# Attention output written by column tiles of 32 straight into layer 1's input layout, with r and k turned by the host and layer 2's product turned over

## The chip, the cores and the metric

The kernel runs on one core of one Trainium2 chip. The metric is the device time of one execution in microseconds (us); lower is better. The core has five engines that run their own instruction streams and meet at semaphores: PE (matrix products into PSUM), DVE and ACT (elementwise work, both can read PSUM), POOL (elementwise work on SBUF) and SP, which here only issues DMAs.

## The reference

A linear recurrence with a decaying state ("attention"), and two feed-forward layers on its output, all in float32. B = 4, H = 8, S = 768, D = 48, so 3072 tokens of 384 features.

```
for t in range(S):
    kt, vt, rt = (k[:, :, t], v[:, :, t], r[:, :, t])
    cur = np.einsum('bhd,bhe->bhde', u[None] * kt, vt)
    y[:, :, t] = np.einsum('bhd,bhde->bhe', rt, state + cur)
    state = w[None, :, :, None] * state + np.einsum('bhd,bhe->bhde', kt, vt)
x = y.transpose(0, 2, 1, 3).reshape(B * S, H * D)
x = ((x @ w_a) * (x @ w_b)) @ w_out                  # layer 1, d_ff 1536
h = x @ w_in; out = (h * np.clip(h + 3, 0, 6) / 6) @ w_out2   # layer 2, d_ff 2048
```

## The kernel before

**Layers.** The tokens are cut into six tiles of 512 (128 steps of each of the four batches). Every operand of the two layers is cut into a high and a low part, and each product is three matmuls (`PRODUCTS`). In layer 1, tile t has 12 blocks i of 128 hidden features. For each, PE runs `up1(t, i, 0)` and `up1(t, i, 1)` (9 matmuls of 512 columns each) and `down1(t, i - 2)` (9 more). ACT copies the first product out of PSUM (`first`), DVE multiplies (`product`), ACT and DVE cut the result (`high`, `low`). Layer 2 has 16 blocks per tile: `up2` is 9 matmuls of 512 columns. `down2` has the token block of g as stationary operand and `w_out2` as moving operand, so it is 12 matmuls of 384 columns and leaves tokens on partitions. Its four sums fill the four banks of `acc_ps`.

**Attention.** It is done in 24 chunks q: 128 steps of one batch. Chunks 0 to 3 make up tile 0 and run ahead of layer 1; the chunks of tile t + 1 run between the matmuls of layer 1 on tile t. For a chunk PE turns r and k (`turn`, 8 transposes), DVE scales them by decay tables (`scale`), PE forms the step-by-step weights (`weights`), ACT writes the diagonal of A (`diagonal`, 8 instructions), DVE masks (`mask`), and PE makes the output (`outputs`: the state's part, L503; the increment of the state, L511; the chunk's own part, L517). Two heads share a product: head 2p on partitions 0 to 47, head 2p + 1 on 64 to 111. POOL (`decayed`) makes r k u and the scaled k. The output sits in PSUM in pairs of heads, which is not layer 1's layout of 3 x 128 features. So `copy_x` copies it to `x_att`, SP issues ten DMAs (`move_x`, L314) into `x_cut`, then `x_high` (ACT, L672) and `x_low` (DVE, L847) cut it.

**Order.** All orders are written out by hand. A tile of layer 1 has 36 slots, one after each group of 9 matmuls; `chunk_of(t, slot, phase)` gives the chunk, if any, whose step with this phase falls in this slot (chunks are 7 slots apart, the first at slot 0). Ahead of layer 1 the loops of `tensor_fast`, `scalar_fast`, `vector_fast`, `pool_fast` and `sync_fast` are interleaved. The weights come as pieces of 128 rows through three staging buffers: SP loads (`load_piece`), ACT takes the high part (L223), POOL the low part (L229). Pieces 0 to 7 belong to the time ahead of layer 1, pieces 8 to 29 go with tile 0, one per slot. SP's list is one queue: a DMA behind a waiting one waits too.

## Time and profile before

| | us |
|---|---|
| median of 3 runs | 1024.04 (1023.21 to 1024.15) |
| the profiled execution: its time, its span | 1024.17, 1022.3 |
| ahead of layer 1, up to its first matmul | 65.86 |
| layer 1, tile 0 (first matmul to first matmul of tile 1) | 101.57 |
| layer 2, from its first matmul to the end of the span | 410.8 |

The profile has the start and duration of every instruction of one execution, and names what released each wait. The time of a run is 1.87 us longer than the span of its profile. PE is busy for 976.0 of 1022.3 us, so the time is that of PE's instruction stream and of the holes in it.

### The profile page before, as it was taken

To read this page: it belongs to the slowest core of one execution; us is meant where nothing else is said; L and a number is where in the kernel's file an instruction comes from. 1 tells how busy PE (TensorE), PEld (TensorE's weight loads), DVE (VectorE), ACT (ScalarE), POOL (GpSimd) and SP (SyncE) were. 2 spreads that over 40 slices of the span, in tenths; PEclk is the share of its full clock that TensorE was granted. 3 is DMA by queue.
4 is the path that set the end of the run, shared out by engine and by line. 5 is a ranking of instruction groups with operands and counts; after the bars stand their busy time and mean duration, and the time that the engine had idled before them with its cause. 6 is when DMAs were issued, how large, how long until landed. Compare 5 with 4: busy or idle time off the path is not lost.

```text
span 1022.3 us, 13497 instructions
## 1 busy us (share of the span) xinstructions
PE 976.0 (95%) x5414; PEld 831.4 (81%) x5414; DVE 377.8 (37%) x575; ACT 339.6 (33%) x671; POOL 183.7 (18%) x162
## 2 busy tenths in 40 slices
PE   6549999999999999999999998999999999999998
PEld 4437778888888878888888887999999999999998
DVE  5414633443344244333332223433334333343332
ACT  3314533323333232332322123333333333333333
POOL 4424640111112012000017557000000000000000
PEclk7559999999999999999999998999999999999999
DMA  5433521111221121112022123010010100100000
GB/s 128 94 96 84 136 44 53 41 36 35 54 55 32 43 51 40 36 51 44 11 78 85 55 58 108 1 31 31 1 63 1 32 31 1 63 1 1 31 1 31
DMA packets 105224, 47.69 MB, mean 47 GB/s; under 512 B 80450, under 2 KB 96707, under 8 KB 105155
## 3 DMA queue, kind: packets, MB, share of 16 engines
q1 hardware_dynamic: 100114, 38.10, 15.3%
q10 hardware_dynamic: 5040, 8.65, 2.3%
q8 instruction: 45, 0.74, 0.3%
q14 instruction: 25, 0.20, 0.1%
HBM read 32.57 MB, written 9.44 MB: 41 GB/s over the span
## 4 chain that ended last, share of the span: by engine, by line
PE 87%; issue 3%; ACT 3%; SPq 2%; DVE 2%; DMA 1%; POOL 1%; DVEq 0%; ACTq 0%
PE up_ps L543 26%; PE acc_ps L625 20%; PE up_ps L608 19%; PE acc_ps L555 14%; SPq L314 2%; ACT A L656 2%; PE att_ps L517 2%; PE att_ps L503 2%; PE att_ps L491 1%; PE acc_ps L481 1%; PE att_ps L481 1%; PE acc_ps L511 1%; DMA w_raw<-in_moe_w_out 0%; ACT g_cut L719 0%; DVE tmp L883 0%
## 5 line engine op out<-in xcount | busy, mean ns | idle before, releaser
L543 PE MATMUL up_ps<-x_cut,w_up 128*128 128x512 f32 x1296 | 318.4, 396 | 18.6 <-issue 17.2
L543 PEld LDWEIGHTS up_ps<-x_cut,w_up 128*128 128x128 f32 x1296 | 240.8, 189 | 74.6 <-issue 20.4
L719 ACT ACTIVATE g_cut<-tmp 128x512 fp32r<-128x512 f32 x168 | 106.1, 632 | 240.1 <-DVE tmp L883 167.1
L891 DVE SCALAR_TENSOR_TENSOR g_cut<-tmp,g_cut 128x512 fp32r<-128x512 f32 x168 | 125.2, 745 | 121.7 <-ACT g_cut L719 121.7
L625 PE MATMUL acc_ps<-w_up,g_cut 128*128 128x384 f32 x864 | 164.1, 338 | 0.0
L625 PEld LDWEIGHTS acc_ps<-w_up,g_cut 128*128 128x128 f32 x864 | 154.7, 189 | 6.5
L555 PE MATMUL acc_ps<-g_cut,w_down 128*128 128x512 f32 x648 | 158.7, 392 | 0.0
L555 PEld LDWEIGHTS acc_ps<-g_cut,w_down 128*128 128x128 f32 x648 | 120.5, 188 | 26.3 <-issue 0.9
L885 DVE SCALAR_TENSOR_TENSOR tmp<-tmp,up_ps 128x512 f32<-128x512 f32 x96 | 66.2, 689 | 198.6 <-ACT tmp L713 198.6
L713 ACT ACTIVATE tmp<-up_ps,three 128x512 f32<-128x512 f32 x96 | 66.1, 689 | 186.6 <-PE up_ps L608 182.3
L883 DVE TENSOR_TENSOR tmp<-tmp,up_ps 128x512 f32<-128x512 f32 x72 | 49.4, 687 | 196.0 <-PE up_ps L543 190.9
L608 PE MATMUL up_ps<-x_cut,w_in_first 128*128 128x512 f32 x432 | 109.5, 399 | 3.0 <-DVE tmp L885 3.0
L608 PE MATMUL up_ps<-x_cut,w_up 128*128 128x512 f32 x432 | 107.7, 393 | 0.0
L608 PEld LDWEIGHTS up_ps<-x_cut,w_in_first 128*128 128x128 f32 x432 | 81.4, 191 | 18.8 <-DVE tmp L885 3.4
L608 PEld LDWEIGHTS up_ps<-x_cut,w_up 128*128 128x128 f32 x432 | 80.3, 188 | 14.6
L711 ACT ACTIVATE tmp<-up_ps 128x512 f32<-128x512 f32 x72 | 42.7, 592 | 125.2 <-PE up_ps L543 125.2
L423 POOL TENSOR_TENSOR rku<-kn,u_all 128x384 f32<-128x384 f32 x24 | 25.5, 1061 | 259.2 <-DMA kn<-in_k 143.2
L656 ACT ACTIVATE A<-ident_sb,own 128x128 f32<-128x128 f32 x192 | 58.7, 389 | 26.7 <-DVE own L814 26.7
L625 PE MATMUL acc_ps<-w_down,g_cut 128*128 128x384 f32 x288 | 54.0, 336 | 0.0
L625 PEld LDWEIGHTS acc_ps<-w_down,g_cut 128*128 128x128 f32 x288 | 51.1, 188 | 2.0
L229 POOL TENSOR_TENSOR w_up<-w_raw,w_up 128x512 fp32r<-128x512 f32 (+1 forms) x36 | 43.9, 1227 | 39.5 <-ACT w_up L223 38.0
L820 DVE COPY_PREDICATED A<-causal_sb,att_ps 128x512 f32<-128x512 int32 x44 | 31.4, 735 | 37.9 <-ACT A L656 23.0
(85 smaller groups left out, 552.8 us busy)
## 6 DMA issues: line engine op xcount, KB each, us to landing
w_raw<-in_moe_w_out SPq DMA_DIRECT2D x28, 192.0 KB, 2.4
rn<-in_r SPq DMA_DIRECT2D x24, 192.0 KB, 2.8
kn<-in_k SPq DMA_DIRECT2D x24, 192.0 KB, 3.5
vn<-in_v SPq DMA_DIRECT2D x24, 192.0 KB, 2.6
layer_out_T<-stage ACTq DMA_DIRECT2D x6, 768.0 KB, 3.7
x_cut<-layer_out_T SPq DMA_DIRECT2D x6, 768.0 KB, 4.2
out<-stage ACTq DMA_DIRECT2D x5, 768.0 KB, 3.4
x_cut<-x_att SPq DMA_DIRECT2D x144, 24.0 KB, 1.8
```

Source lines behind the costliest of these rows:

```text
L229: nc.gpsimd.tensor_tensor(out=pieces[m][1](LO), in0=raw_of(m), in1=pieces[m][1](HI).bitcast(F32), op=ALU.subtract).then_inc(s_w_cut, 1)
L543: mm = pe.matmul(up_ps[:, m, :], w_up[:, a, m, c, cols], x_cut[:, t % 2, b, c, :], start=(c == 0 and z == 0), stop=(c == KC - 1 and z == 2))
L555: mm = pe.matmul(acc_ps[:, j, :], w_down[:, a, i, j * P:(j + 1) * P], g_cut[:, (t * N1 + i) % GR, b, :], start=(i == 0 and z == 0), stop=( ...
L608: mm = pe.matmul(up_ps[:, i % 2, :], in2_at(a, c, i), x_cut[:, t % 2, b, c, :], start=(c == 0 and z == 0), stop=(c == KC - 1 and z == 2))
L625: mm = pe.matmul(acc_ps[:, j, 0:DM], g_cut[:, n % GR, a, j * P:(j + 1) * P], wo2_at(b, i), start=(i == 0 and z == 0), stop=(last and z == 2))
L656: ins = nc.scalar.activation(A[:, half, p, :], id_sb[:], ACT.Copy, scale=own[:, q % 2, h:h + 1])
L711: nc.scalar.activation(tmp[:, i % 2, :], src, ACT.Copy).then_inc(s_act1, 1)
L713: nc.scalar.activation(tmp[:, i % 2, :], src, ACT.Relu, bias=three[:, 0:1]).then_inc(s_act1, 1)
L719: nc.scalar.activation(g_cut[:, n % GR, HI, :], tmp[:, n % 2, :], ACT.Copy, scale=1.0 if n < TILES * N1 else 1.0 / 6.0).then_inc(s_gh, 1)
L883: dve.tensor_tensor(out=tm, in0=tm, in1=up_ps[:, 1, :], op=ALU.mult).then_inc(s_g, 1)
L885: dve.scalar_tensor_tensor(out=tm, in0=tm, scalar=6.0, in1=up_ps[:, n % 2, :], op0=ALU.min, op1=ALU.mult).then_inc(s_g, 1)
L891: dve.scalar_tensor_tensor(out=lo, in0=tmp[:, n % 2, :], scalar=1.0 if n < TILES * N1 else 1.0 / 6.0, in1=hi.bitcast(F32), op0=ALU.mult, o ...
```

## The change

The host lays r and k out with features on partitions, in pairs of heads (`rk_turned`), and lays r, k, v and the last 16 columns of v, padded to 32 (`v_rest`), side by side (`natural`). `turn` is gone, and `scale` is one instruction on SBUF, in place. The output is made in tiles of 32 columns of the array: the first 32 features of each head go to partitions 32 (h mod 4) of two column blocks, the last 16 features of a pair of heads to one block of 32. That is layer 1's input layout if the rows of `w_a` and `w_b` are reordered, which the host does. `copy_x`, `x_att` and the ten DMAs are gone; `x_high` and `x_low` read PSUM. A gets two buffers, the banks are assigned anew, the order of the steps changes, and the first chunk's step in a tile moves to slot 6 (`OFFSET`). In layer 2 `down2` has `w_out2` as stationary and g as moving operand (9 matmuls of 512 columns), its sums alternate between `acc_ps` and `att_ps`, and the output leaves turned; the host turns it back.

```diff
+OFFSET = 6
...
-            j, rest = divmod(slot - phase, PERIOD)
+            j, rest = divmod(slot - OFFSET - phase, PERIOD)
...
-        def banks(q):
-            if q < B and q % 2:
-                return up_ps[:, 0], up_ps[:, 1], acc_ps[:, 0]
-            return acc_ps[:, 3], att_ps[:, 0], att_ps[:, 1]
+        def y_bank(q):
+            return acc_ps[:, 0] if q in (0, 2) else att_ps[:, 0]
+
+        def a_banks(q):
+            return (up_ps[:, 0], up_ps[:, 1]) if q in (0, 2) else (att_ps[:, 1], att_ps[:, 2])
+
+        def d_bank(q):
+            if q < B:
+                return acc_ps[:, 1 + q % 2, (q // 2) * NP * D:(q // 2 + 1) * NP * D]
+            return att_ps[:, 1, 0:NP * D]
...
-        def move_x(sp, q):
-            tile = q // B
-            if tile >= 2:
-                sp.wait_ge(s_ub, N1 * (tile - 1))
-            sp.wait_ge(s_xc, q + 1)
-            for h in range(H):
...
-                    sp.dma_start(x_cut[part:part + n, tile % 2, LO, c, cols_of(q)].bitcast(F32),
-                                 x_att[rows, q % 2, h // 2, :]).then_inc(s_xmv[q % 2], 16)
...
+            if 2 <= q < CHUNKS:
+                sp.wait_ge(s_y, q - RING + 1)
+            if q < CHUNKS:
+                sp.dma_start(rkT[0:W2, q % RING], rk_turned[q]).then_inc(s_ld[q % RING], 16)
+
+        def load_natural(sp, q):
+            if 2 <= q < CHUNKS:
+                sp.wait_ge(s_y, q - RING + 1)
+                sp.wait_ge(s_own, q - RING + 1)
+            if q < CHUNKS:
+                sp.dma_start(nat[:, q % RING], natural[q]).then_inc(s_ldn[q % RING], 16)
...
+            load_natural(sp, 0)
             sp.dma_start(causal_sb[:], causal).then_inc(s_const, 16)
-            load_v(sp, 0)
             load_rk(sp, 1)
-            load_v(sp, 1)
+            load_natural(sp, 1)
...
+            for q in range(2, B + 2):
+                load_rk(sp, q)
+                load_natural(sp, q)
+                if q + 3 < EARLY:
+                    load_piece(sp, q + 3)
+            load_piece(sp, EARLY)
             for t in range(TILES - 1):
                 for slot in range(3 * N1):
                     if t == 0 and EARLY + 1 + slot < LAYER1:
                         load_piece(sp, EARLY + 1 + slot)
-                    if (q := chunk_of(t, slot, 2)) is not None:
-                        next_rk(sp, q + RING)
-                    if (q := chunk_of(t, slot, 5)) is not None:
-                        next_v(sp, q + RING)
-                        move_x(sp, q)
+                    if (q := chunk_of(t, slot, 3)) is not None:
+                        load_rk(sp, q + RING)
+                        load_natural(sp, q + RING)
...
+            pool.wait_ge(s_ldn[q % RING], 16 * (q // RING + 1))
+            nc.gpsimd.tensor_tensor(out=r_nat(q), in0=r_nat(q), in1=k_nat(q), op=ALU.mult).then_inc(s_rk, 1)
+            pool.wait_ge(s_rk, q + 1)
+            nc.gpsimd.tensor_tensor(out=r_nat(q), in0=r_nat(q), in1=u_all[:], op=ALU.mult).then_inc(s_rku, 1)
             if has_state(q):
-                if q >= 2:
-                    pool.wait_ge(s_delta, q - 1)
                 pool.wait_ge(s_tab, NP)
-                nc.gpsimd.tensor_tensor(out=k_hat[:, q % 2], in0=kc, in1=tab_s[:], op=ALU.mult).then_inc(s_kh, 1)
+                nc.gpsimd.tensor_tensor(out=k_nat(q), in0=k_nat(q), in1=tab_s[:], op=ALU.mult).then_inc(s_kh, 1)
...
-                    if (q := chunk_of(t, slot, 3)) is not None and q + 1 < CHUNKS:
+                    if (q := chunk_of(t, slot, 0)) is not None and q + 1 < CHUNKS:
                         decayed(pool, q + 1)
...
-        def turn(pe, q):
-            pe.wait_ge(s_ld[q % RING], 32 * (q // RING + 1))
+        def weights(pe, q):
+            pe.wait_ge(s_sc, q + 1)
...
-                for p in range(NP):
-                    flat = src[:, q % RING, 2 * p:2 * p + 2, :].rearrange("t h d -> t (h d)")
-                    mm = pe.transpose(banks(q)[z][0:W2, p * CH:(p + 1) * CH], flat[:, 0:W2], id_sb[:])
-                mm.then_inc(s_rT, 1)
...
+            if last >= 0:
+                pe.wait_ge(s_A, 2 * (last + 1))
+                if q >= B and has_state(last):
+                    pe.wait_ge(s_state, PARTS * (last + 1))
...
         def outputs(pe, q):
-            d_ps, _, y_ps = banks(q)
+            y_ps = y_bank(q)
             earlier = q >= B
-            pe.wait_ge(s_A, 2 * q + 2)
+            place = lambda c: slice(c * CH, (c + 1) * CH)
+            if before(q) >= 0:
+                pe.wait_ge(s_x_cut, before(q) + 1)
...
-                    pe.matmul(y_ps[0:W2, p * CH:(p + 1) * CH], state[0:W2, q % B, p, :], rT[0:W2, q % 2, p, :],
-                              start=(p == 0), stop=False, skip_group_check=True)
-            pe.wait_ge(s_ldv[q % RING], 16 * (q // RING + 1))
+                    part = HP * (p % 2)
+                    pe.matmul(y_ps[part:part + HP, place(p // 2)], state[0:W2, q % B, p, 0:2 * EM],
+                              rkT[0:W2, q % RING, 0, p, :], start=(p < 2), stop=False, skip_group_check=True)
...
+                        mm = pe.matmul(d_bank(q)[rows, p * D:(p + 1) * D], k_nat(q)[:, 2 * p + half, :],
+                                       v_nat(q)[:, 2 * p + half, :], start=True, stop=True, skip_group_check=True)
                 mm.then_inc(s_delta, 1)
-            for p in range(NP):
-                for half in range(2):
-                    rows = slice(HP * half, HP * half + D)
-                    mm = pe.matmul(y_ps[rows, p * CH:(p + 1) * CH], vn[:, q % RING, 2 * p + half, :],
-                                   A[:, half, p, :], start=not earlier, stop=True, skip_group_check=True)
+            if earlier:
+                for p in range(NP):
+                    part = EM * p
+                    pe.matmul(y_ps[part:part + EM, place(2)], state[0:W2, q % B, p, 2 * EM:2 * D],
+                              rkT[0:W2, q % RING, 0, p, :], start=False, stop=False, skip_group_check=True)
+            pe.wait_ge(s_A, 2 * q + 2)
+            for h in range(H):
+                part = EM * (h % HQ)
+                pe.matmul(y_ps[part:part + EM, place(h // HQ)], v_nat(q)[:, h, 0:EM], A[:, q % 2, h % 2, h // 2, :],
+                          start=(not earlier and h < HQ), stop=True, skip_group_check=True)
+            for half in range(2):
+                for p in range(NP):
+                    part = EM * p
+                    mm = pe.matmul(y_ps[part:part + EM, place(2)], v_rest(q)[:, 2 * p + half, :],
+                                   A[:, q % 2, half, p, :], start=False, stop=(half == 1), skip_group_check=True)
             mm.then_inc(s_y, 1)
 
         def beside_pe(pe, t, slot):
             if (q := chunk_of(t, slot, 0)) is not None:
-                turn(pe, q)
-            if (q := chunk_of(t, slot, 2)) is not None:
                 weights(pe, q)
-            if (q := chunk_of(t, slot, 4)) is not None:
+            if (q := chunk_of(t, slot, 3)) is not None:
                 outputs(pe, q)
...
+            if i == 0 and t == 0 and fast:
+                pe.wait_ge(s_state, PARTS * B)
...
             weights(pe, 0)
+            weights(pe, 1)
             outputs(pe, 0)
-            turn(pe, 2)
-            weights(pe, 1)
+            weights(pe, 2)
+            pe.wait_ge(s_tab, NP)
             outputs(pe, 1)
-            turn(pe, 3)
-            weights(pe, 2)
+            weights(pe, 3)
             outputs(pe, 2)
-            weights(pe, 3)
             outputs(pe, 3)
-            pe.wait_ge(s_state, 2 * B)
             tensor_layer1(pe, True)
...
-                    mm = pe.matmul(acc_ps[:, j, 0:DM], g_cut[:, n % GR, a, j * P:(j + 1) * P], wo2_at(b, i),
+                    mm = pe.matmul(sums(t)[:, j, :], wo2_at(a, i)[:, j * P:(j + 1) * P], g_cut[:, n % GR, b, :],
...
+        def sums(t):
+            return acc_ps if t % 2 else att_ps
...
-        def copy_x(act, q):
-            act.wait_ge(s_y, q + 1)
...
+        def diagonal(act, q, half):
+            if half == 0:
+                act.wait_ge(s_own, q + 1)
+                if q >= 2:
+                    act.wait_ge(s_y, q - 1)
+            for p in range(NP):
+                h = 2 * p + half
+                ins = nc.scalar.activation(A[:, q % 2, half, p, :], id_sb[:], ACT.Copy, scale=own[:, q % 2, h:h + 1])
+            ins.then_inc(s_diag, 1)
...
-                act.wait_ge(s_xmv[q % 2], 16 * MOVES * (q // 2 + 1))
+                if tile >= 2 and q % B == 0:
+                    act.wait_ge(s_ub, N1 * (tile - 1))
+                act.wait_ge(s_y, q + 1)
+                src = y_bank(q)[:, 0:KC * CH].rearrange("p (c s) -> p c s", c=KC)
...
-            if (q := chunk_of(t, slot, 1)) is not None:
-                diagonal(act, q)
-            if (q := chunk_of(t, slot, 5)) is not None:
-                copy_x(act, q)
-            if (q := chunk_of(t, slot, 9)) is not None:
+            if t == 0 and slot in (2, 3):
+                diagonal(act, B, slot - 2)
+            if (q := chunk_of(t, slot, 3)) is not None:
                 x_high(act, q, True)
+            for half in range(2):
+                if (q := chunk_of(t, slot, 4 + half)) is not None and q + 1 < CHUNKS:
+                    diagonal(act, q + 1, half)
...
-            for j in range(JT):
-                nc.scalar.activation(st2[:, j, :], acc_ps[:, j, 0:DM], ACT.Copy).then_inc(s_acc, 1)
-            act.wait_ge(s_acc, KC * TILES + JT * (t + 1))
-            act.dma_start(out_v[t], st2).then_inc(s_st, 16)
+            for j in range(KC):
+                nc.scalar.activation(st[:, j, :], sums(t)[:, j, :], ACT.Copy).then_inc(s_acc, 1)
...
-            for z, (tab, dst) in enumerate(((tab_r, rT[0:W2, q % 2]), (tab_k, kT[0:W2]))):
-                dve.wait_ge(s_rT, 2 * q + z + 1)
-                if z == 1 and q >= 1:
-                    dve.wait_ge(s_P, 2 * q)
-                dve.tensor_tensor(out=dst.rearrange("d p t -> d (p t)"), in0=banks(q)[z][0:W2, :],
-                                  in1=tab[0:W2].rearrange("d p t -> d (p t)"), op=ALU.mult).then_inc(s_sc, 1)
+            dve.wait_ge(s_ld[q % RING], 16 * (q // RING + 1))
+            flat = lambda x: x.rearrange("d z p t -> d (z p t)")
+            dve.tensor_tensor(out=flat(rkT[0:W2, q % RING]), in0=flat(rkT[0:W2, q % RING]), in1=flat(tab_rk[0:W2]),
+                              op=ALU.mult).then_inc(s_sc, 1)
...
+                for e, at in ((slice(0, EM), EM * half), (slice(EM, D), 2 * EM + ER * half)):
+                    blk = state[rows, b, :, at:at + e.stop - e.start]
+                    if q < B:
+                        dve.tensor_copy(blk, inc[rows, :, e]).then_inc(s_state, 1)
+                    else:
+                        dve.tensor_tensor(out=blk, in0=blk, in1=inc[rows, :, e], op=ALU.add).then_inc(s_state, 1)
...
         def beside_dve(dve, t, slot):
+            if t == 0 and slot < 2:
+                next_state(dve, 2 * slot)
+                next_state(dve, 2 * slot + 1)
+            if t == 0 and slot == 1:
+                own_weight(dve, B)
+            if t == 0 and slot == 2:
+                scale(dve, B)
             if (q := chunk_of(t, slot, 0)) is not None:
-                scale(dve, q)
-            if (q := chunk_of(t, slot, 1)) is not None:
-                own_weight(dve, q)
-            if (q := chunk_of(t, slot, 2)) is not None:
                 mask(dve, q)
-            if (q := chunk_of(t, slot, 5)) is not None:
+            if (q := chunk_of(t, slot, 1)) is not None and q + 1 < CHUNKS:
+                scale(dve, q + 1)
+            if (q := chunk_of(t, slot, 3)) is not None:
+                x_low(dve, q, True)
+                if q + 1 < CHUNKS:
+                    own_weight(dve, q + 1)
+            if (q := chunk_of(t, slot, 4)) is not None:
                 next_state(dve, q)
...
+            scale(dve, 1)
             for q in range(B):
                 mask(dve, q)
-                if q >= 2:
-                    x_low(dve, q - 2)
                 if q + 1 < B:
-                    scale(dve, q + 1)
                     own_weight(dve, q + 1)
-                next_state(dve, q)
-            x_low(dve, B - 2)
-            x_low(dve, B - 1)
+                if q + 2 < B:
+                    scale(dve, q + 2)
+                if q >= 1:
+                    x_low(dve, q - 1, True)
+            x_low(dve, B - 1, True)
             vector_layer1(dve, True)
...
+    rest = _np.zeros((T, B, CH, H, 32), _np.float32)
+    rest[..., 0::2, 0:16], rest[..., 1::2, 16:32] = by_step[2][..., 0::2, 32:], by_step[2][..., 1::2, 32:]
+    natural = _np.concatenate([x.reshape(T, B, CH, -1) for x in (*by_step, rest)], axis=-1)
```

## Rows read from the trace of the kernel before

**Rows 1.** The chain that ended last: start, duration, what (us).
```profile
14.39 2.44 ACT A L656 x8
...
48.63 17.23 issue
...
161.47 6.12 PE acc_ps L555 x27
...
254.43 6.12 PE acc_ps L555 x27
...
537.99 12.24 PE up_ps L543 x54
```
**Rows 2.** Timeline ahead of layer 1: start, duration, engine, instruction [idle before <- releaser].
```profile
13.81 0.54 DVE L814 TENSOR_REDUCE own<-rku 128x8 f32<-128x384 f32 x1
...
21.99 0.55 DVE L814 TENSOR_REDUCE own<-rku 128x8 f32<-128x384 f32 x1 [3.15 <-POOL rku L425]
...
33.31 0.52 ACT L672 ACTIVATE x_cut<-x_cut 128x384 fp32r<-128x384 f32 x1 [7.26 <-DMA x_cut<-x_att]
...
42.12 0.55 DVE L814 TENSOR_REDUCE own<-rku 128x8 f32<-128x384 f32 x1 [1.99 <-POOL rku L425]
...
65.20 0.56 DVE L847 TENSOR_TENSOR x_cut<-x_cut 128x384 fp32r<-128x384 f32 x1 [7.81 <-ACT x_cut L672]
```
**Rows 3.** PE's timeline in layer 1, tile 1.
```profile
189.06 0.60 PE L481 MATMUL acc_ps<-ident_sb,rn 128*112 128x128 f32 x4
...
189.85 2.31 PE L543 MATMUL up_ps<-x_cut,w_up 128*128 128x512 f32 x9
192.00 2.20 PE L555 MATMUL acc_ps<-g_cut,w_down 128*128 128x512 f32 x9
...
199.44 1.04 PE L503 MATMUL att_ps<-rT,state_fast 112*112 112x128 f32 x8
200.41 0.56 PE L511 MATMUL acc_ps<-vn,k_hat 128*48 128x48 f32 x16
200.80 1.04 PE L517 MATMUL att_ps<-A,vn 128*48 128x128 f32 x16
201.78 2.36 PE L555 MATMUL acc_ps<-g_cut,w_down 128*128 128x512 f32 x9
203.98 4.25 PE L543 MATMUL up_ps<-x_cut,w_up 128*128 128x512 f32 x18
```
**Rows 4.** PE's timeline in layer 2, an early and a late block.
```profile
625.84 2.24 PE L608 MATMUL up_ps<-x_cut,w_in_first 128*128 128x512 f32 x9
...
1006.82 2.24 PE L608 MATMUL up_ps<-x_cut,w_up 128*128 128x512 f32 x9
```
**Rows 5.** Who waited for whom, whole span: in total, times, longest (us).
```profile
PE att_ps L503 <- DVE A L820: 4.4, 2, 2.4
```
**Rows 6.** Timeline of layer 1, tiles 0 and 1: a wait of ACT, a wait of PE.
```profile
97.77 0.53 ACT L223 ACTIVATE w_down<-w_raw 128x384 fp32r<-128x384 f32 x1 [6.54 <-DMA w_raw<-in_moe_w_out]
...
178.24 2.37 PE L543 MATMUL up_ps<-x_cut,w_up 128*128 128x512 f32 x9 [0.26 <-ACT tmp L711]
```
**Rows 7.** One stretch: length, busy time of each engine, granted PE clock, DMA share, GB/s.
```profile
65.80:69.00 3.20, 3.13 (x8) 2.49 (x9) 0.00 (x0) 0.00 (x0) 0.00 (x0) 0.50 0.43 160
```
**Rows 8.** DMA queues (packets, MB, share of 16 engines) and one issue (times, KB, us to landing).
```profile
q1 hardware_dynamic: 100114, 38.10, 15.3%
q10 hardware_dynamic: 5040, 8.65, 2.3%
...
x_cut<-layer_out_T SPq DMA_DIRECT2D x6, 768.0 KB, 4.2
```
**Rows 9.** `x_low` on DVE: one instance in tile 1; its group in 251:345 (busy, mean ns).
```profile
198.03 1.18 DVE L847 TENSOR_TENSOR x_cut<-x_cut 128x384 fp32r<-128x384 f32 x1
...
L847 DVE TENSOR_TENSOR x_cut<-x_cut 128x384 fp32r<-128x384 f32 x4 | 2.2, 548 | 2.1 <-ACT x_cut L672 2.1
```
**Rows 10.** The end of the timeline.
```profile
1018.05 1.99 ACT L755 ACTIVATE stage<-acc_ps 128x384 f32<-128x384 f32 x4 [2.69 <-PE acc_ps L625]
```

More of the change, by code:

```diff
@@ L322, in load_x1 @@
                 sp.wait_ge(s_ub, N1 * (tile - 1))
-            for c in range(KC):
-                dst = x_cut[:, tile % 2, LO, c, :].bitcast(F32).rearrange("p (b s) -> p b s", b=B)
-                sp.dma_start(dst, xT_v[c, :, :, tile * CH:(tile + 1) * CH]).then_inc(s_x_loaded, 16)
+            cols = slice(tile * CH, (tile + 1) * CH)
+            for h in range(H):
+                for c, rows, part in ((h // HQ, slice(0, EM), EM * (h % HQ)), (KC - 1, slice(EM, D), ER * h)):
+                    n = rows.stop - rows.start
+                    dst = x_cut[part:part + n, tile % 2, LO, c, :].bitcast(F32).rearrange("p (b s) -> p b s", b=B)
+                    sp.dma_start(dst, xT_v[h, rows, :, cols]).then_inc(s_x_loaded, 16)
         def load_x2(sp, t):
@@ L337, in first_loads @@
             sp.dma_start(w_row[:], w.rearrange("(a h) d -> a (h d)", a=1)).then_inc(s_row, 16)
-            with nc.allow_non_contiguous_dma(reason="the decays, one to a partition, once"):
-                sp.wait_ge(s_gaps, 1)
-                w_rows = w.rearrange("(p two) d -> two d p", two=2)
-                for half in range(2):
-                    sp.dma_start(w_col[half * HP:half * HP + D, :], w_rows[half]).then_inc(s_w_col, 16)
-            sp.wait_ge(s_gaps, 3)
+            sp.dma_start(w_col[:], w_pairs).then_inc(s_w_col, 16)
             load_rk(sp, 0)
@@ L490, in weights @@
                     rows = slice(HP * half, HP * half + D)
-                    mm = pe.matmul(banks(q)[1 + half][:, p * CH:(p + 1) * CH], kT[rows, p, :],
-                                   rT[rows, q % 2, p, :], start=True, stop=True)
+                    mm = pe.matmul(a_banks(q)[half][:, p * CH:(p + 1) * CH], rkT[rows, q % RING, 1, p, :],
+                                   rkT[rows, q % RING, 0, p, :], start=True, stop=True)
                     if p == NP - 1:
@@ L645, in tensor_layer2 @@
                     down2(pe, t, i)
-        def diagonal(act, q):
-            act.wait_ge(s_own, q + 1)
-            act.wait_ge(s_ident, 16)
-            if q >= 1:
-                act.wait_ge(s_y, q)
-            for half in range(2):
-                for p in range(NP):
-                    h = 2 * p + half
-                    ins = nc.scalar.activation(A[:, half, p, :], id_sb[:], ACT.Copy, scale=own[:, q % 2, h:h + 1])
-                ins.then_inc(s_diag, 1)
-        def copy_x(act, q):
-            act.wait_ge(s_y, q + 1)
-            if q >= 2:
-                act.wait_ge(s_xmv[q % 2], 16 * MOVES * (q // 2))
-            nc.scalar.activation(x_att[0:W2, q % 2].rearrange("d p t -> d (p t)"), banks(q)[2][0:W2, :],
-                                 ACT.Copy).then_inc(s_xc, 1)
+        def diagonal(act, q, half):
[7 more added lines that the diff above has]
+            ins.then_inc(s_diag, 1)
         def x_high(act, q, fast):
@@ L777, in scalar_fast @@
                 act.activation(tab_s[:, 2 * p:2 * p + 2, :],
[L778 removed]
+                               att_ps[:, 0, p * CH:(p + 1) * CH].rearrange("s (h d) -> s h d", h=2)[:, :, 0:D],
                                ACT.Copy).then_inc(s_tab, 1)
+            act.wait_ge(s_ident, 16)
             for q in range(B):
[L781 removed]
+                for half in range(2):
+                    diagonal(act, q, half)
                 for m in range(2 * q, 2 * q + 2):
```

250 lines of the change are left out of this document (93 added, 157 removed).

## The prediction

> **What bounds the kernel now.** I read the chain that ended last first. From its first layer-1 matmul at 65.86 on, it is almost only PE, so the time is the stretch ahead of layer 1, plus PE's own work, plus the holes in it.
>
> Ahead of layer 1, two things follow one another. While the chunks are made, `own_weight` (DVE), `diagonal` (ACT), the high and low parts of two weight pieces (ACT, POOL) and `decayed` (POOL) hand on to each other: L814 of chunk 0 starts at 13.81, of chunk 1 at 21.99, so a lap is 8.18 us, with 2.44 for the diagonal [rows 1, 2]. Chunk 3's starts at 42.12, not at 13.81 + 3 x 8.18 = 38.35, because ACT stood 7.26 us at `x_high` for the ten DMAs of `move_x` [rows 2]. Then PE has nothing from 48.63 to 65.86 (17.23 us, [rows 1]): it waits for `x_cut` of chunks 2 and 3, whose DMAs SP issues one by one, and whose `x_low` runs at 65.20 [rows 2].
>
> In layer 1, 54 matmuls of 512 columns take 12.24, 0.2267 each, so the 27 of a block take 6.12, and the 324 of a tile 73.44. Tile 1 takes 254.43 - 161.47 = 92.96 [rows 1]. The 19.52 above 73.44 are four chunks, 4.88 each. PE's timeline splits a chunk [rows 3]. `turn`: from 189.06 to the next group at 192.00 are 2.94, less 2.04 for nine matmuls: 0.90. `outputs`: from 199.44 to 203.98 less 2.04: 2.50. In this, L503 has 8 instructions in 0.97, L511 16 in 0.39, L517 16 in 0.98. L503 uses all columns at 0.107 an instruction (0.86, and 0.11 until the next form starts); L517, two tiles of 48 columns side by side, needs 0.054. L511 shows that PE starts an instruction every 0.024.
>
> In layer 2 an `up2` and a `down2` take (1006.82 - 625.84) / 91 = 4.187 [rows 4], where 18 matmuls of 512 columns would take 4.08 [rows 1].
>
> Tile 0 of layer 1 took 101.57, 8.6 more than tile 1. In it PE stood 4.4 us for the mask [rows 5]; one such wait stands behind ACT, that waited 6.54 for a weight piece queued on SP behind ten moves [rows 6]. The first 3.2 us run at a granted clock of 0.50, 1.2 GHz, after PE's idle stretch [rows 7]; that costs some 3 us and I leave it, since PE will idle before layer 1 again.
>
> **The change part by part.** The sum is made against the profiled execution's 1024.17 (span 1022.3 and 1.87 around it), 0.13 above the median.
>
> *`move_x` and `copy_x` gone, ahead of layer 1.* The lap itself stays: its ops are as long as before, and `scale` is not in it. Own weight of chunk 3 falls to 38.4. From there diagonal, mask and outputs took 48.63 - 42.12 = 6.5, so 44.9, and `x_high` and `x_low` (0.52, 0.56) give 46.0: the lower bound. But a new chain runs beside it: `load_rk` of q waits for `outputs` of q - 2, and piece 7 stands on SP behind chunk 4's loads. A chunk now loads 112 x 4096 B and 128 x 5632 B, 1.18 MB against 0.59. Rate: the queue with the larger packets moved 8.65 MB in 2.3% of 16 x 1022.3 us, 368 GB/s; the other, with many small ones, 38.10 MB in 15.3%, 244 GB/s; the packets are now large, so I take 368. Latency: 768 KB in 4.2 [rows 8], less 2.1 for the data, 2.1. Chunk 1: own weight 22.0, diagonal to 24.9, mask after `scale` of chunk 2 to 27.0, outputs to 30.2 (PE at 1.2 GHz). `load_rk(3)`: 30.2 + 0.6 + 2.1 + 1.2 = 34.1; `scale` 1.4, mask 1.5, outputs 2.6: 39.6. Then two loads and piece 7 (1.43 MB, 3.9, and latency 2.1): 45.8; its high part 0.6, two `x_high`, an `x_low`: 47.9. `scale` of 1024 elements from SBUF: `x_low` from SBUF takes 0.548 for 384 alone, 1.18 beside a POOL op [rows 9], so 1.46 or 3.1. Bounds for the start: 46.0; and with 244 GB/s (+3.2) and two contended `scale` (+3.4), 54.5. I take 47.9, nearest to the rows with large transfers: **-18** (-11 to -20).
>
> *Tile 0.* SP no longer issues ten moves between weight pieces, only two loads. A piece behind them lands some 6 us after `outputs`, at most 0.5 late for ACT, whose next work for PE is due 8 us after. Of the 4.4 [rows 5] I take back **-4** (0 to -4.4).
>
> *`turn`.* 20 chunks x 0.90 [rows 3]: **-18.0**. Nothing hides it on PE and nothing replaces it there; DVE's two `scale` become one of about the same length, ahead by six slots. Bounds: its 0.79 of start-to-start, -15.8, and -18.
>
> *`outputs`.* No row shows tiles of 32 columns. The state's first part is 8 instructions on tiles of 64, two abreast: 0.43, and 0.10 to change form. L511 stays, 0.39. The second part, 8 instructions on tiles of 32, and y, 32 instructions (two blocks of eight products, two instructions each): four abreast 0.107 / 4 = 0.027 each, above the 0.024 at which PE can start them [rows 3], so 0.21 + 0.86, with 0.10 and 0.12 for the changes of form and 0.16 behind. Sum 2.37 against 2.50: **-2.6** over 20 chunks. The other bound is two abreast as L517 shows, 0.054: 0.43 + 1.71, so 3.44: +18.8. I take four, because L517's two tiles run wholly side by side and the start rate allows four.
>
> The Trainium skill ("TensorE: Matmul & The Clock Gate", Measured speedup vs the span model) reports 2.38 instead of 3 for three column tiles of 32 at 512 columns. By that share, 0.79, an estimate for the 1.07 us of the 32-column work is 1.35, +5.6 in all, and the sum would be 976. No run here shows it yet.
>
> *Waits on the other engines.* `x_high` makes ACT wait for `outputs` and `x_low` and `own_weight` stand behind it on DVE. After an A group DVE is free 0.5 + 0.6 + 0.6 = 1.7 after `outputs` ends; the next `product` is due 2.04 after it, and PE needs that product 4.1 later. The mask ends 1.5 after `weights`, also under 2.04. `next_state` has four adds instead of two, but in a slot with 4 us to spare. So nothing. If that cover goes, each chunk costs up to 1 us. The wait for ACT of 0.26 per tile [rows 6] lies in the slots 0 to 5 that `OFFSET` empties: **-1.1** over tiles 1 to 4 (0 to -1.3).
>
> *Layer 2.* 96 blocks x (4.187 - 4.080) = **-10.2**. Columns per `down2` are the same 4608; nine starts replace twelve. The form is layer 1's, so I give it no range beyond 9 to 10.5. The two sets of banks remove waits that cost PE nothing.
>
> *End.* The last copy is 512 wide instead of 384 (0.50 each now, [rows 10]) and its DMA 256 KB instead of 192: **+0.3**.
>
> Sum: -18 - 4 - 18.0 - 2.6 - 1.1 - 10.2 + 0.3 = -53.6, so **970.6 us**.
>
> **The rivals.** *Two abreast.* The 32-column tiles overlap only in pairs, as an instruction waits for the one before it in its tile. For it: no row shows more than two; each product is two instructions in a row on the same tile. Against: L517 has that order too and its tiles still pair fully. 1.07 us more per chunk is 21.4, and outputs at 1.2 GHz ahead of layer 1 lengthen the load chain by 3: 995.
>
> *Between four and two* (three abreast, 0.036 an instruction): 40 x 0.009 x 20 = 7, 978. The Trainium skill's figure above would look like this.
>
> *The loads bind.* 244 GB/s and contended `scale`: 6.6 later ahead of layer 1, and tile 0's waits stay for half, 2: 979. For it: attention's bytes double. Against: 1.18 MB per 18 us is 66 GB/s, far under either rate.
>
> *Slower than before: one after another.* The 32-column tiles don't overlap at all: 40 instructions x (0.107 - 0.027) = 3.2 per chunk, 64 us, and some 10 ahead of layer 1: 1045. It decides from 2.7 us per chunk. Against it speak the pairs of L517.
>
> *The gain doesn't arrive* (PE waits for the new hand-offs in every chunk, 2.7 each): 1024.
>
> **How the numbers follow.** Forecast 0.60 (own range 961 to 983), between four and two 0.12, two abreast 0.13, loads 0.10, one after another 0.03, no gain 0.02. The range 961 to 995 leaves out about 0.15. A change under 0.2% (2 us) can't be told from none. Faster 0.96, same 0.01, slower 0.03.
>
> **What would show it.** No L481. First layer-1 matmul near 48. Tile 1 in 92.96 - 4 x 1.03 - 0.3 = 88.5. A start of y's instructions every 0.027 (0.054 if two abreast). Layer 2 at 4.08 per block. PE waits in tile 0 under 1 us. The prediction is wrong if `outputs` exceeds 2.8 us, if layer 1 starts after 52, or if PE waits for DVE or ACT in tiles 1 to 4.

## The result, and the profile after

The changed kernel takes 972.42 us (median of 4, 970.29 to 974.63) beside 1024.1 for the kernel before (4 runs, 1023.21 to 1027.56): ratio 0.949 [0.9459, 0.9521]. Run again beside later experiments it gave 970.65 (6 runs, 966.36 to 974.7); over all ten runs its median is 971.7. The forecast was 970.6, range 961 to 995. The profiled execution took 973.0, span 971.2, and is 1.3 above that median.

The chain that ended last in the kernel after, cut to one line a tile (start, duration, what):
```profile
3.43 8.64 DMA causal_sb<-in_causal
...
15.11 0.55 DVE own L765
...
21.98 5.76 DMA rkT<-in_rk_turned
...
27.77 1.57 DVE rkT L758
...
34.20 3.58 DMA rkT<-in_rk_turned
...
37.80 1.94 DVE rkT L758
...
45.48 6.49 DMA w_raw<-in_moe_w_out
...
139.77 6.12 PE acc_ps L516 x27
...
228.09 6.12 PE acc_ps L516 x27
...
316.41 6.12 PE acc_ps L516 x27
...
565.08 6.14 PE acc_ps L516 x27
```
Against [rows 1] it shows where the time came from. The marks are the first matmul of layer 1 and each tile's last 27 `down1` matmuls.

| stretch | before | after | difference | forecast |
|---|---|---|---|---|
| to the first matmul of layer 1 | 65.86 | 54.00 | -11.9 | -18 |
| from there to tile 0's mark | 95.61 | 85.77 | -9.8 | -8.1 |
| to tile 5's mark (605.31, 565.08) | 443.84 | 425.31 | -18.5 | -17.6 |
| from there to the end | 416.99 | 406.12 | -10.9 | -9.9 |
| sum | | | -51.1 | -53.6 |

(The forecast's `turn`, `outputs` and ACT terms are dealt out here: (18.0 + 2.6)/20 = 1.03 a chunk, four of them and the -4 in tile 0, sixteen and -1.1 in tiles 1 to 4. The last row holds layer 2's -10.2 and the +0.3 of the end.)

The second profile of the same kernel (e11) has its first matmul of layer 1 at 52.56, tile 0's mark at 137.37 and tile 5's at 562.68, with a span of 969.8. Its four differences are -13.3, -10.8, -18.5 and -9.9. So the first two rows and the last one move by 1 to 1.4 us from one execution to the next, and the third doesn't move.

PE's timeline of a chunk in layer 1 after, to be laid beside [rows 3]:
```profile
97.22 0.66 PE L452 MATMUL att_ps<-rkT,state_fast 112*64 112x128 f32 x8
97.71 0.53 PE L462 MATMUL att_ps<-nat 128*48 128x48 f32 x16
98.17 0.43 PE L468 MATMUL att_ps<-rkT,state_fast 112*32 112x128 f32 x8
98.41 0.62 PE L473 MATMUL att_ps<-A,nat 128*32 128x128 f32 x16
98.85 0.62 PE L478 MATMUL att_ps<-A,nat 128*32 128x128 f32 x16
99.40 2.33 PE L502 MATMUL up_ps<-x_cut,w_up 128*128 128x512 f32 x9
101.57 2.20 PE L516 MATMUL acc_ps<-g_cut,w_down 128*128 128x512 f32 x9
```
From one start to the next, the 16 instructions of L473 take 98.85 - 98.41 = 0.44, so 0.0275 each: a quarter of the 0.107 that an instruction using all columns took. One by one, their starts come in fours: four within 0.02 us, and the next four 0.11 after the first of them. The 32-column tiles run four abreast. `outputs` is 101.57 - 97.22 - 2.04 = 2.31 (forecast 2.37), and there is no transposing group any more.

Ahead of layer 1 the timeline of after shows late transfers (the bracket is the idle time before and its releaser):
```profile
12.28 1.94 DVE L758 TENSOR_TENSOR rkT<-rkT,tab_rk 112x1024 f32<-112x1024 f32 x1 [2.10 <-DMA causal_sb<-in_causal]
...
27.77 1.56 DVE L758 TENSOR_TENSOR rkT<-rkT,tab_rk 112x1024 f32<-112x1024 f32 x1 [3.86 <-DMA rkT<-in_rk_turned]
...
37.80 1.93 DVE L758 TENSOR_TENSOR rkT<-rkT,tab_rk 112x1024 f32<-112x1024 f32 x1 [4.71 <-DMA rkT<-in_rk_turned]
...
51.99 0.52 ACT L220 ACTIVATE w_down<-w_raw 128x384 fp32r<-128x384 f32 x1 [6.58 <-DMA w_raw<-in_moe_w_out]
...
54.00 6.33 PE L502 MATMUL up_ps<-x_cut,w_up 128*128 128x512 f32 x15 [7.00 <-DVE x_cut L800]
```
`scale` (L758) waited 2.10 for the mask, 3.86 and 4.71 for r and k, and at the end ACT waited 6.58 for weight piece 7 while it had two `x_high` behind it; PE was empty for 7.00.

### The profile page after: what moved, and what is told of

It reads as the page before. It is cut to its first block, busy times and chain, and to the rows that moved or that the text cites. A ratio compares the mean times of both kernels' runs of the same rounds, so it can differ in the third digit from the quotient of the medians.

```text
span 971.2 us, 13219 instructions
## 1 busy us (share of the span) xinstructions
PE 935.7 (96%) x5478; PEld 763.1 (79%) x5478; DVE 369.1 (38%) x588; ACT 328.7 (34%) x641; POOL 183.9 (19%) x162
## 3 DMA queue, kind: packets, MB, share of 16 engines
q1 hardware_dynamic: 18290, 47.52, 15.3%
## 4 chain that ended last, share of the span: by engine, by line
PE 94%; DMA 3%; DVE 1%; issue 1%; ACT 0%; SPq 0%; POOL 0%; ACTq 0%; DVEq 0%
PE up_ps L502 31%; PE up_ps L565 20%; PE acc_ps L516 15%; PE att_ps L579 10%; PE acc_ps L579 10%; PE att_ps L437 3%; PE att_ps L452 1%; PE att_ps L473 1%; PE att_ps L478 1%; DMA rkT<-in_rk_turned 1%; DMA causal_sb<-in_causal 1%; PE att_ps L468 1%; DMA w_raw<-in_moe_w_out 1%; DVE rkT L758 1%; PE att_ps L462 1%
## 5 line engine op out<-in xcount | busy, mean ns | idle before, releaser
L502 PE MATMUL up_ps<-x_cut,w_up 128*128 128x512 f32 x1296 | 312.2, 395 | 7.3 <-DVE x_cut L800 7.0
L565 PE MATMUL up_ps<-x_cut,w_in_first 128*128 128x512 f32 x432 | 107.2, 393 | 3.4 <-DVE tmp L845 3.4
L565 PE MATMUL up_ps<-x_cut,w_up 128*128 128x512 f32 x432 | 105.7, 389 | 0.0
L382 POOL TENSOR_TENSOR nat<-nat 128x384 f32<-128x384 f32 x24 | 25.8, 1077 | 299.7 <-DMA nat<-in_natural 296.2
L579 PE MATMUL att_ps<-g_cut,w_up 128*128 128x512 f32 x324 | 79.3, 389 | 0.0
L579 PE MATMUL acc_ps<-g_cut,w_up 128*128 128x512 f32 x324 | 79.3, 389 | 0.0
L579 PEld LDWEIGHTS att_ps<-g_cut,w_up 128*128 128x128 f32 x324 | 60.8, 188 | 12.7
L579 PEld LDWEIGHTS acc_ps<-g_cut,w_up 128*128 128x128 f32 x324 | 60.8, 188 | 12.6
```

Source lines behind the costliest of these rows:

```text
L502: mm = pe.matmul(up_ps[:, m, :], w_up[:, a, m, c, cols], x_cut[:, t % 2, b, c, :], start=(c == 0 and z == 0), stop=(c == KC - 1 and z == 2))
L565: mm = pe.matmul(up_ps[:, i % 2, :], in2_at(a, c, i), x_cut[:, t % 2, b, c, :], start=(c == 0 and z == 0), stop=(c == KC - 1 and z == 2))
L579: mm = pe.matmul(sums(t)[:, j, :], wo2_at(a, i)[:, j * P:(j + 1) * P], g_cut[:, n % GR, b, :], start=(i == 0 and z == 0), stop=(last and z ...
```

## The experiments

Medians are set beside the kernel after's 971.7. Its own runs spread over 8 us, so a difference in the median under 2 us is read from the profile's marks, or not at all. The marks are those of one execution each, and they too differ between executions of one kernel: with the loads in the same order, layer 1 started at 54.00, 52.56 (e11), 54.08 (e1), 54.78 (e2), 52.02 (e3), 52.75 (e8) and 53.19 (e10).

**e1: layer 2's product turned back.** `down2` again in 12 matmuls of 384 columns, its four sums in one set of banks, output not turned, everything else as after.
```
-  pe.matmul(sums(t)[:, j, :], wo2_at(a, i)[:, j*P:(j+1)*P], g_cut[:, n % GR, b, :], ...)
+  pe.matmul(sums(j)[:, 0:DM], g_cut[:, n % GR, a, j*P:(j+1)*P], wo2_at(b, i), ...)
```


> The changed kernel with layer 2's down2 turned back (12 matmuls of 384 columns, four banks, tokens on partitions). My theory: a block of layer 2 goes from 4.08 back to 4.187 us, so +10.2 us, and nothing moves ahead of layer 2: 982 to 984 us. Rival, that the single set of sums also makes PE wait at the tile boundaries: +12 us or more, with waits for ACT at the first down2 of a tile.

981.47 (ratio 0.9566 [0.9545, 0.9586]), span 981.0 with the last mark of layer 1 at 565.12, where after has 565.08. So all of the 9.8 us between the spans lies in layer 2. The forecast had 10.2 for the matmuls less 0.3 for the end. The profile of e1 has no wait of PE for ACT in layer 2, so the rival that the single set of banks costs something is out.

**e2: two products in a row on the same 32-column tile.**
```
-  for h in range(H):
+  for h in (0, 4, 1, 5, 2, 6, 3, 7):
```
and in the second loop p outside, half inside.

> The same products of outputs, but in an order in which two products (four instructions) in a row go to the same 32-column tile, instead of a new tile each time. Theory A, PE starts in program order and an instruction waits for its own tile: 32 instructions need about 25 steps of 0.107 instead of 8, so outputs grows by about 1.8 us, some +36 us. Theory B, each tile works off its own queue and later instructions pass: no change, y's 32 instructions stay at 0.88 us. The start of 4 tiles within 0.02 us, although each product is two instructions in a row, speaks for B or for an order of the instructions that the program does not show.

973.24 (0.9489 [0.9474, 0.9505]). PE's timeline of the experiment:
```profile
80.52 0.66 PE L473 MATMUL att_ps<-A,nat 128*32 128x128 f32 x16
80.96 0.67 PE L478 MATMUL att_ps<-A,nat 128*32 128x128 f32 x16
81.56 1.66 PE L502 MATMUL up_ps<-x_cut,w_up 128*128 128x512 f32 x6
```
The y products take 81.56 - 80.52 = 1.04 instead of 0.99. Had each instruction waited for its own tile and held up those behind it, some 36 us more were expected; the run is within 2 us of after. So an instruction does not hold up those behind it for other tiles, and the rival "two abreast" had no ground in either order.

**e3: the transposes issued again**, their result unused, two slots ahead of `weights`.
```
+  for src in (r_nat(q), k_nat(q)):
+      for p in range(NP):
+          pe.transpose(att_ps[0:2*D, 2, p*CH:(p+1)*CH], flat(src, p), id_sb[:])
```


> The 8 transposes of r and k per chunk are issued again for the 20 chunks beside layer 1, two slots ahead of weights, their result unused. My theory: 0.90 us each as before, +18.0 us (990 us), and no wait elsewhere. Rival, that part of turn's cost before lay in waits that came with it: under +16 us.

986.97 (0.9637 [0.9609, 0.9666]). PE's timeline and the chain's marks of tiles 0 and 1:
```profile
101.80 1.04 PE L490 MATMUL att_ps<-ident_sb,nat 128*96 128x128 f32 x8
102.59 4.34 PE L514 MATMUL up_ps<-x_cut,w_up 128*128 128x512 f32 x18
```
```profile
139.75 6.12 PE acc_ps L528 x27
...
231.67 6.12 PE acc_ps L528 x27
```
A tile takes 91.92 instead of 88.32: 3.60, or 0.90 a chunk, as forecast. Tile 0 grows by only 2.0 (139.75 less its start at 52.02 is 87.73, after has 85.77), so there some of the 3.6 lies in waits that are there anyway. (Against e11, whose tile 0 took 84.81, it is 2.9.) 14.4 + 2.0 is 16.4; the medians say 15.3, less than the 18.0 expected and under the 16 that the rival named. The spans differ by 13.1: layer 1 also started 2.0 sooner than in after, and the last stretch took 404.80 instead of 406.12, which is a matter of the clock (see "Layer 2" below) and not of the transposes.

**e4: weight piece 7 ahead of chunk 4's loads** in SP's queue.
```
   load_natural(sp, q)
-  if q + 3 < EARLY: load_piece(sp, q + 3)
+  if q == 2: load_piece(sp, 5)
+  if q == 3: load_piece(sp, 6); load_piece(sp, 7)
```


> Only SP's order ahead of layer 1 changes: weight piece 7 is loaded before chunk 4's r, k and v instead of behind them. If the 6.6 us that ACT waits for piece 7 set the start of layer 1, the start moves from 54.0 to about 49 (outputs of chunk 3 end near 47.0, then x_high and x_low), 967 us. If another wait stands right behind (chunk 5's loads, x_cut of chunk 3), less than 2 us are gained.

967.63 (0.9443 [0.9427, 0.9459]); layer 1 starts at 45.88:
```profile
45.88 10.29 PE L505 MATMUL up_ps<-x_cut,w_up 128*128 128x512 f32 x37 [1.20 <-DVE x_cut L803]
```
PE's wait there is 1.20 instead of 7.00. Of the 8.1 us by which the start moved, tile 0's mark keeps 7.2 (132.54 against 139.77), and the medians 4.1. Not all of the 8.1 is the edit's. From own weights of chunk 3 to the first matmul e4 took 6.2 (39.67 to 45.88), where after took 12.1 (41.95 to 54.00): 5.8 is gained there. The other 2.3 lie ahead of it, where nothing was changed. Tile 0 also has a new wait of 2.3 for DVE's product, and against e11's mark the gain is 4.8. That fits the medians.

**e5: identity, u and mask loaded first.**
```
-  load_rk(0), ident, u, load_natural(0), causal
+  ident, u, causal, load_rk(0), load_natural(0)
```


> The kernel after, with three small loads (identity, u, causal mask) put ahead of r/k chunk 0 and of the rows of chunk 0 in the first queue. Theory A (the mask's late landing is part of what is missing ahead of layer 1: in the kernel after VectorE waits 2.10 us for the mask before the scaling at 12.28, own weights of chunk 0 come at 15.11): own weights of chunk 0 near 13.9, layer 1 starts about 1.2 us sooner, total 971.2. Theory B (r/k chunk 0 then lands that much later, or the load of weight piece 7 absorbs it, since the queue holds it until chunk 3's place is free anyway): total within 0.5 us of 972.4. Theory C (moving them costs): layer 1 starts later than 54.0.

971.77 (0.9486 [0.9466, 0.9505]). Own weights of chunk 0 came at 13.28, but in other runs with the old order the mask was sooner too:
```profile
10.77 1.94 DVE L762 TENSOR_TENSOR rkT<-rkT,tab_rk 112x1024 f32<-112x1024 f32 x1 [0.70 <-DMA causal_sb<-in_causal]
```
This is e8, with own weights at 13.60. In all nine profiles with the old order they came between 13.39 (e3) and 15.11 (after), the middle one at 14.12 (e2); with the mask first they came at 13.28, 13.18 (e7) and 12.90 (e9). So the 2.10 in the profile of after belongs to the latest of nine draws, and the edit is worth some 0.8 us at this point. Neither the median nor the start of layer 1 (52.19, where the old order has 52.02 to 54.78) can show whether it arrives.

**e6: a third place for r and k**, added to e4, so that each r/k chunk is loaded one chunk sooner.
```
+  rkX = sb("rkT_third", [P, 1, 2, NP, CH], of=att)
+  load_rk(sp, 2)                  # before weight piece 3
-  load_rk(sp, q); load_natural(sp, q)
+  load_natural(sp, q); load_rk(sp, q + 1)
```


> Weight piece 7 ahead as in e4, and a third place for the turned r and k alone, so that r/k chunk 2 is loaded in the first queue ahead of weight piece 3 and every later r/k chunk one chunk sooner; the rows (nat) keep two places. In e4 the laps between own weights were 8.25, 8.67 and 9.17 and VectorE waited 2.46 and 4.02 us for r/k of chunks 2 and 3 just before their scaling. Theory A (the r/k load is in the loop that sets a lap): laps near 7.5, layer 1 starts 2 us or more ahead of e4's 45.9, total near 965. Theory B (the rows' two places set the lap, with load 5.7, three POOL products 3, reduce, diagonal and mask): laps as in e4, total 967.6 within 0.7.

964.24 (0.9415 [0.9391, 0.9439]). The chain that ended last now runs through other work:
```profile
13.61 0.56 DVE own L773
...
21.85 0.56 DVE own L773
...
30.04 0.56 DVE own L773
...
33.67 2.50 POOL w_up L227 x2
...
38.22 0.56 DVE own L773
...
44.66 0.57 DVE x_cut L808
45.27 7.08 PE up_ps L510 x18
```
Laps of 8.24, 8.19 and 8.18: the 8.18 of before, which the forecast had for every lap. The 7.5 expected here did not come, so the total that was expected with it, 965, came out near for another reason. The start gained only 0.6 over e4, and the median 3.4; of that I can place 1.4, by tile 0's mark (131.10 against 132.54). The profile of e4 (966.0) is itself 1.6 below e4's median and that of e6 is e6's median, so the profiled executions differ by 1.8 only.

**e7: e4, e5 and e6 together.**

> All three edits together: weight piece 7 ahead (e4), third place for r/k (e6), mask first (e5). If the pieces add: 967.6 - 1.2 (e5's theory A) - 2 (e6's theory A) = 964.4. If the rows' ring alone sets the laps and the mask is hidden: 967.6.

963.56 (0.9406 [0.9386, 0.9426]), layer 1 from 44.86: within 0.7 of e6, which is no measurable difference.

**e8 and e10: 18 and 28 idle matmuls in PE's wait ahead of layer 1**, in the kernel after.
```
   outputs(pe, 3)
+  for _ in range(18): pe.matmul(up_ps[:, 1, :], w_up[:, HI, 0, 0, 0:P], w_up[:, HI, 0, 0, 0:TOK], ...)
```


> The kernel after with 18 extra 128x512 matmuls between the outputs of chunk 3 and the first of layer 1, in the 7 us in which TensorE waits there (results overwritten; layer 1's first accumulation starts anew). In the kernel after the first 24 matmuls of layer 1 take 8.38 us, where 24 in tile 1 take 5.4: 3 us are lost at a low granted clock. Theory A (the idle stretch lets the clock fall and the start of layer 1 pays for it): the first 24 take near 5.5, total 972.4 - 2.5 = 969.9. Theory B (TensorE ahead of layer 1 isn't what holds the clock down, or tile 0 then waits for its weight pieces anyway): within 0.7 of 972.4. If the 18 take over 7 us, layer 1 starts later by the excess, at most 0.8.

> As e8, with 28 extra matmuls instead of 18: in e8 the 18 took 4.38 us and left 3.16 us of wait, and the clock fell once more 2 us into layer 1. 28 take 6.8 us at that rate and fill the wait of 7.0. Theory A: the first block of layer 1 ends 2.1 us after its start instead of 4.24 in the kernel after and 3.23 in e8; about 1 us below e8, 967.4. Theory B (the clock at the start of layer 1 doesn't depend on what fills the wait): equals e8, 968.5.

968.45 (0.9453 [0.9433, 0.9474]) and 968.51 (0.9464 [0.9451, 0.9478]). The windows of after (length, busy PE, PEld, DVE, ACT, POOL, then PE's granted clock):
```profile
48.00:52.00 4.00, 0.00 (x0) 0.00 (x0) 0.00 (x0) 0.01 (x1) 0.00 (x0) 0.68 1.03 316
...
54.00:56.00 2.00, 2.00 (x5) 1.61 (x6) 1.55 (x8) 0.00 (x0) 1.92 (x3) 0.50 0.87 329
56.00:58.00 2.00, 2.00 (x6) 1.53 (x5) 0.00 (x0) 0.00 (x0) 0.58 (x1) 0.50 0.02 8
```
And the same of e10:
```profile
48.00:52.00 4.00, 4.00 (x20) 3.29 (x19) 0.00 (x0) 0.82 (x3) 0.22 (x1) 1.00 1.05 305
...
54.00:56.00 2.00, 2.00 (x10) 1.66 (x9) 0.81 (x4) 0.42 (x1) 1.82 (x2) 1.00 0.55 195
56.00:58.00 2.00, 2.00 (x10) 1.65 (x10) 0.31 (x1) 0.70 (x2) 1.23 (x1) 1.00 0.00 0
```
With PE at work through the wait (e10), the clock is at its upper level (1.00, 2.4 GHz) from the first matmul of layer 1; in after, with PE idle for 7.00, it is at the lower (0.50). In e8 the 18 matmuls left 3.16 us idle. Layer 1 then began at 1.00, and the clock fell soon after its start:
```profile
54.00:56.00 2.00, 2.00 (x6) 1.58 (x5) 0.40 (x2) 0.02 (x1) 1.35 (x2) 0.50 0.21 82
```
ACT copied the first block 4.24 us after the start in after, 3.23 in e8, 2.39 in e10. Tile 0 up to its mark took 85.77, 84.77 and 83.52, but 84.81 in e11, which has no idle matmuls: there e8 shows no gain, and e10 one of 1.3 to 2.3. By the medians both gain 3.2 against the ten runs of after, and e10 gains 2.1 against e11, which ran beside it, with overlapping intervals. So the earlier first block is shown, and a gain in the whole time of 2 to 3 us is likely but not secured. The 1 us expected between e8 and e10 does not show in the medians.

**e9: e7 with 15 idle matmuls**: 6 before `outputs(3)`, 5 inside it ahead of the wait for the mask, 4 behind it.

> e7 (963.56) with 15 extra 128x512 matmuls in three of TensorE's waits just ahead of layer 1: 6 before the outputs of chunk 3, 5 before its y products, 4 after them. In e6 the first nine matmuls of layer 1 ended 4.25 us after the start, at half clock, and a block of nine in tile 1 takes 2.04. Theory A (TensorE's short, light work ahead of layer 1 leaves the clock at its lower level and layer 1 pays for it): the first block ends some 2 us sooner, total 961.5. Theory B (ends of the first blocks are hidden behind the weight pieces that tile 0 waits for): 963.6 within 0.7. If the extra matmuls run at half clock (0.43 each) 6 of them take 2.6 us in a 2.45 us wait and cost nothing to speak of.

961.75 (0.9402 [0.9384, 0.9419]), the lowest median. PE's timeline:
```profile
42.51 1.19 PE L569 MATMUL up_ps<-w_up 128*128 128x512 f32 x4
43.78 10.49 PE L514 MATMUL up_ps<-x_cut,w_up 128*128 128x512 f32 x45
```
and its window from 44 on:
```profile
44.00:48.00 4.00, 4.00 (x19) 3.27 (x19) 1.33 (x7) 0.60 (x1) 2.04 (x3) 1.00 0.97 331
```
In e7 the same window holds 7 matmuls at a clock of 0.50. Tile 0's mark is 128.31 against e7's 130.47, and half of these 2.2 is there at the start of layer 1 already (43.78 against 44.86). The medians differ by 1.8, but the kernel before was also 1.0 faster beside e9 than beside e7 (1023.89 and 1024.87), and the ratios, 0.9402 and 0.9406, don't tell the two apart.

**e11: the kernel after once more.**

> The kernel after, unchanged, beside e9 and e10 on the same chip: 972.4 again within 1.5; it gives the spread against which e5, e8 and e10 are read.

970.65 (0.9478 [0.9454, 0.9502]), just outside the 972.4 within 1.5 that was expected; layer 1 from 52.56, after a wait of 6.8.

## Why the prediction was right, and where its steps were off

The forecast missed the first run of the changed kernel by 1.8 us (970.6 and 972.42) because the terms that make up most of it were right, each by the mechanism named. One was mis-sized: ahead of layer 1. By its own sign, "if layer 1 starts after 52", the prediction is wrong there.

**`turn`** is shown: 0.90 a chunk was the right size in tiles 1 to 4 (e3), and too large in tile 0, where the transposes put back cost 2.0 to 2.9 instead of 3.6. Put back into the changed kernel they cost 15 to 17 us in all (15.3 by the medians, 16.4 or 17.3 by the marks), not 18.0.

**`outputs`** is shown: four abreast, 2.31 against 2.37 forecast. With the two bounds far apart (-2.6 and +18.8), the choice by the start rate of L511 and the full pairing of L517 held; it was an inference from pairs, and no row had shown four. e2 shows that the order of the products doesn't carry it. The rate that the Trainium skill ("TensorE: Matmul & The Clock Gate", Measured speedup vs the span model) reports for three column tiles of 32, 2.38, was for other shapes; these four, with 128 moving columns, ran at 3.9 (0.107 / 0.0275).

**ACT's wait of 0.26 a tile** went. A tile is 92.96 - 88.32 = 4.64 shorter: 3.60 for `turn`, 4 x (2.50 - 2.31) = 0.76, 0.26, sum 4.62. PE waits in no tile from 1 to 4.

**Tile 0** gave 9.84, of which 4 x 1.09 is the chunks' work (3.60 and 0.76 as above). PE was idle in it for 5.31 before (the mask 4.4, the state 0.7, ACT 0.3) and 0.34 after, so 5.0 for waits, where I had 4. The remaining 0.5 fits the first chunk: before, its `turn` ran at the low clock and took 1.56 (69.84 to 71.40) instead of 0.90. The wait for the mask behind ten moves is gone; PE's waits in layer 1 after are these (line, releaser, total, times, longest), besides the 7.0 at the start:
```profile
PE up_ps L502 <- DVE tmp L843: 0.3, 1, 0.3
```

**Layer 2** is shown by e1. A block goes from 584.44 to 588.52, 4.08:
```profile
584.44 2.20 PE L565 MATMUL up_ps<-x_cut,w_in_first 128*128 128x512 f32 x9
586.48 2.20 PE L579 MATMUL att_ps<-g_cut,w_up 128*128 128x512 f32 x9
588.52 2.20 PE L565 MATMUL up_ps<-x_cut,w_in_first 128*128 128x512 f32 x9
```
The stretch gave 0.9 us more than the -10.2 + 0.3 (416.99 - 406.12 = 10.87). It lies at the boundary between the layers, where PE waits some 3 us in both kernels. The windows of before and then of after show it:
```profile
622.00:624.00 2.00, 2.00 (x7) 1.81 (x6) 0.73 (x2) 0.69 (x1) 2.00 (x2) 0.50 0.00 0
```
```profile
582.00:584.00 2.00, 2.00 (x11) 1.60 (x10) 0.91 (x2) 0.69 (x2) 2.00 (x2) 1.00 0.00 0
```
In before the granted clock was still 0.50 there, in after it was back at 1.00. This is no effect of the change, for the second profile of the changed kernel (e11) has the longer stretch at 0.50 too. The chain of after and then of e11, behind the wait:
```profile
578.70 3.82 PE up_ps L565 x9
...
584.60 2.04 PE up_ps L565 x9
```
```profile
576.22 4.21 PE up_ps L565 x9
...
583.16 2.06 PE up_ps L565 x9
```
The same 18 matmuls take 5.90 and 6.94. In e3, where the clock did not fall at this place at all, they take 4.38. With e11 the last stretch gives 416.99 - 407.10 = 9.9, the forecast's number. Why the clock comes back sooner in one execution than in another was not tried.

**Ahead of layer 1** is the term that was mis-sized: -11.9 instead of -18, inside the bounds of -11 to -20. The chain was the forecast's own, less one step: `load_rk` waits for the outputs of two chunks before, `scale` stands ahead of the mask on DVE, and piece 7 is behind chunk 4's loads. The step left out is that `weights` of the next chunk stands ahead of `outputs` on PE. What it measured, step by step:

| step | forecast | after |
|---|---|---|
| own weights of chunk 1 | 22.0 | 23.36 |
| r/k of chunk 3 issued | 30.2 | 34.20 |
| `scale` of chunk 3 ends | 35.5 | 39.74 |
| outputs end, chunk 4's loads issued | 39.6 | 44.60 |
| piece 7 landed | 45.8 | 51.97 |
| first matmul | 47.9 | 54.00 |

The first 1.3 is the mask, the latest of nine draws (0.3 in e11). The next 2.7 are mainly the r/k load of chunk 2: 5.76 us from issue, where I had taken 3.9 for one by itself. The r/k load of chunk 3 took only 3.58, with the same 704 KB of rows issued right behind it. In the seven profiles with this order of loads the first took 4.50 to 6.38 and the second 3.48 to 3.90. What only chunk 2's load has is two weight pieces of 256 KB issued just ahead of it (20.10 to 21.65); at the forecast's 368 GB/s they are an estimated 1.4 us. That they are the cause is argued and not tried apart.

From there to the end of `scale` of chunk 3 the forecast had 5.3 and the trace 5.5: `scale` took 1.94 beside a POOL product instead of 1.4, and its load 0.3 less than forecast. The next 0.8 is `weights` of chunk 3, 2.0 at the granted clock of 0.50, where the forecast had a mask of 1.5, and `outputs` at 2.8 instead of 2.6. The last three loads took 7.4 from issue instead of 6.2. These three had been priced as one, and a little too large (1.43 MB, where piece 7 has 192 KB and the sum is 1.38). In the trace the loads of chunk 5 were issued from 47.07 on, while piece 7 was still on its way; that this made the difference wasn't tried. The rates of 368 and 244 GB/s are those of whole queues of the kernel before, and no run measured one of these loads alone. e4 and e6 show what those loads were worth: with piece 7 ahead the start is 45.9, and with r and k in time the laps are 8.18 and the start 45.3, just under the forecast's lower bound of 46.0. So the lower bound was the right chain with the loads taken away, and the forecast should have stood nearer the upper end.

The total came out near the forecast partly by luck. In the profile of after 6.1 us are missing ahead of layer 1, and 1.7, 0.9 and 1.0 more than forecast came in the other rows of the table; the last 1.0 is a draw of the clock. In e11 4.7 are missing there, and 2.7 and 0.9 came back. The 0.9 in tiles 1 to 4 is `outputs` at 2.31 instead of 2.37.

**The clock.** The forecast left the 3 us of low clock as they were, and they stayed. e8 and e10 show that a part of them can be bought back with idle matmuls, which the forecast hadn't asked.

**The rivals.** "Two abreast", "between four and two" and "one after another" are refuted by the timeline: four starts within 0.02 us, 0.11 from one four to the next. e2 removes the reason given for the first of them. "The loads bind" had the right mechanism ahead of layer 1, and not in tile 0.

**Left open.** What makes the prologue vary from run to run: layer 1 started between 52.02 and 54.78 in seven profiles with the same loads. The medians moved less than the marks in e4 and more in e6 and e8, and the draw of the profiled execution accounts for most of that: it lay 1.3 above the median in after (973.0 and 971.7), 1.6 below it in e4 and 2.3 above it in e8.
